# Attention in two halves of 64 tokens, in quadrants and row halves of the array

### Which function is being tuned?

```python
def _attn_ref(r, k, v, w, u):               # (4, 8, 768, 48): batch, heads, tokens, head size
    state = np.zeros((B, H, D, D))
    for t in range(S):
        kt, vt, rt = k[:, :, t], v[:, :, t], r[:, :, t]
        cur = np.einsum('bhd,bhe->bhde', u[None] * kt, vt)
        y[:, :, t] = np.einsum('bhd,bhde->bhe', rt, state + cur)
        state = w[None, :, :, None] * state + np.einsum('bhd,bhe->bhde', kt, vt)

def _moe_ref(x, w_in, w_out):               # 3072 x 384, 2048 hidden
    h = x @ w_in
    g = np.where(h >= 1, h, np.where(h <= -1, 0.0, (h + 1) ** 2 / 4))
    return g @ w_out

def _moe2_ref(x, expert_emb, tau, w1, w2):  # 8 experts, 1024 hidden
    logits = unit_rows(x) @ unit_rows(expert_emb).T / tau
    expert_idx, gate_w = argmax(logits), softmax(logits) at expert_idx
    out[mask_e] = gate_w[mask_e] * (relu(x[mask_e] @ w1[e]) @ w2[e])
```

### What was edited?

From the fifth tile on, a tile is handled as two halves of 64 tokens. Scores are taken within a half only (64 rows by 64 columns, two halves by odd and even heads); the state after the first half is kept in `half_state` and serves the second. The update is made per head and half, in 64 x 48 pieces. State products and masked-score products of y have 64 instead of 128 moving columns, the latter on 64 of the 128 rows. Everything lies in `a_ps[0]` and `a_ps[1]`, and both transposes go to `l_ps`: that of k before y, that of r after it. VectorE adds the update in two steps of two instructions. The code for loads, and of the first four tiles, changes only in semaphores' names.

```diff
+    sc_at = used[0] - H * P * 4
+    sc_half = again("sc_half", [P, H, HT], FP32, sc_at)
+    half_state = again("half_state", [P, HD], FP32, sc_at + H * HT * 4)
+    half_ident = again("half_ident", [P, HT], FP32, sc_at + H * HT * 4 + HD * 4)
+    half_mask = mask[:, :, 0:HT]
...
-        return tile_set(it).banks if it < B else (a_ps[0], l_ps)
+        return tile_set(it).banks if it < B else (a_ps[0], l_ps) if it == B else (l_ps, l_ps)
 
     def state_bank(it):
 
-        return h_ps[1] if it == 0 else first[it].banks[0] if it < B else l_ps
+        return h_ps[1] if it == 0 else first[it].banks[0]
+
+    def sc_tile(it):
+
+        return first[it].sc_m if it < B else sc_half
...
+    def half_scores(odd):
+
+        return a_ps[odd][:, 0:NPAIR * HT].rearrange("p (q t) -> p q t", q=NPAIR)
+
+    def half_update(half, odd):
+
+        return a_ps[half][DP * odd:DP * odd + DP, NPAIR * HT:NPAIR * (HT + D)].rearrange("p (q e) -> p q e", q=NPAIR)
+
+    def own_block(t, odd):
+
+        return t[DP * odd:DP * odd + DP].rearrange("p (q e) -> p q e", q=NPAIR)[:, :, D * odd:D * odd + D]
+
+    def half_y(half):
+
+        return a_ps[half][:, 0:KD * HT].rearrange("p (k t) -> p k t", k=KD)
...
+        def turned_r(it):
+            wait(act, "y_done", it - 1)
+            wait(act, "rt_done", it)
+            raises(act.activation(set_a.rT[:, :], turn_banks(it)[0][:, :], ACT.Copy), "rt_sb")
+
+        def turned_k(it):
+            wait(act, "sc_done", it - 1)
+            wait(act, "kt_done", it)
+            raises(act.activation(set_a.kT[:, :], turn_banks(it)[1][:, :], ACT.Copy), "kt_sb")
 
         def rows_y(it):
 
             c, b, a = it // B, it % B, tile_set(it)
             wait(act, "y_done", it)
             wait(act, "h_done", c - 2)
-            raises(act.activation(x0T[:, c % 2, 0, :, b * P:(b + 1) * P],
-                                  a.banks[1][:, 0:HD].rearrange("p (k t) -> p k t", k=KD), ACT.Copy), "x_hi")
+            if it < B:
+                last = act.activation(x0T[:, c % 2, 0, :, b * P:(b + 1) * P],
+                                      a.banks[1][:, 0:HD].rearrange("p (k t) -> p k t", k=KD), ACT.Copy)
+            else:
+                for half in range(2):
...
+                if attn and f % 4 == 2 and it + 1 < NTILE:
+                    turned_k(it + 1)
...
-                        turned_rk(it + 1)
+                        turned_r(it + 1)
...
+                wait(dve, "sc_done", it, odd + 1 if it < B else 2)
+                given = mask if it < B else half_mask
+                src = a.banks[odd][:, :].rearrange("p (h t) -> p h t", h=NPAIR) if it < B else half_scores(odd)
+                raises(dve.copy_predicated(sc_tile(it)[:, odd::2, :], given[:, :, :].bitcast(INT32), src), "masked")
...
-        def sum_state(it):
+        def add_update(it, half):
+
+            dst, src = (half_state, state[:, it % B]) if half == 0 else (sum_t, half_state)
             wait(dve, "u_done", it)
-            raises(dve.tensor_tensor(sum_t[:, :], state_bank(it)[:, 0:HD], state[:, it % B], ALU.add), "summed")
+            wait(dve, "sc_done", it)
+            if half:
+                wait(dve, "halved", it - B)
+            for odd in range(2):
+                last = dve.tensor_tensor(own_block(dst[:, :], odd), half_update(half, odd), own_block(src[:, :], odd), ALU.add)
+            raises(last, ("halved", "summed")[half])
...
+                    add_update(it, 0)
+                    if it + 1 < NTILE:
+                        scale_k(it + 1)
                     if it < LAST:
-                        sum_state(it)
+                        add_update(it, 1)
                     if it + 1 < NTILE:
                         scale_r(it + 1)
-                        scale_k(it + 1)
...
+        def turn_to(it, j):
+            src = (tile_set(it).rs, tile_set(it).ks)[j]
+            for pr in range(NPAIR):
+                last = pe.transpose(turn_banks(it)[j][:, pr * P:(pr + 1) * P], flat(src[:, 2 * pr:2 * pr + 2]), ident[:, :])
+            raises(last, ("rt_done", "kt_done")[j])
...
+        def turn_k(it):
+            wait(pe, "scaled", it - B)
+            wait(pe, "rt_sb", it - 1)
+            wait(pe, "kt_sb", it - 1)
+            logits_through(pe, it, 3)
+            if it == 2 * B + 1:
+                pe.wait_ge(e_step, 2 + NORM_STEPS + 6)
+            turn_to(it, 1)
+
+        def turn_r(it):
+            wait(pe, "r_scaled", it - B)
+            wait(pe, "kt_sb", it)
+            turn_to(it, 0)
...
+        def half_updates(it):
+
+            v, a = rkv[:, it % B, 2], set_a
             v_here(pe, it)
-            y = a.banks[1]
-
-            def strip(kk, s):
-                return y[s * HALF:(s + 1) * HALF, kk * P:(kk + 1) * P]
+            wait(pe, "scaled", it - B)
+            wait(pe, "rt_sb", it)
+            wait(pe, "x_lo", it - 1)
+            for pr in range(NPAIR):
+                for odd in range(2):
+                    for half in range(2 if it < LAST else 1):
+                        rows, h = half_rows(half), 2 * pr + odd
+                        last = pe.matmul(half_update(half, odd)[:, pr], a.ks[rows, h], v[rows, h], start=True, stop=True,
+                                         skip_group_check=True)
+            raises(last, "u_done")
+
+        def half_score(it):
+
+            a = set_a
+            wait(pe, "rt_sb", it)
+            wait(pe, "kt_sb", it)
+            for pr in range(NPAIR):
+                for half in range(2):
+                    cols = slice(pr * P + half * HT, pr * P + (half + 1) * HT)
+                    for odd in range(2):
+                        rows = slice(DP * odd, DP * odd + D)
+                        last = pe.matmul(half_scores(odd)[half_rows(half), pr], a.kT[rows, cols], a.rT[rows, cols],
+                                         start=True, stop=True, skip_group_check=True)
+                        if pr == NPAIR - 1 and half == 1:
+                            raises(last, "sc_done")
+
+        def half_ys(it):
+
+            b, a, sc = it % B, set_a, sc_tile(it)
+            v, rest = rkv[:, b, 2], vz[:, it % 2]
+            v_here(pe, it)
+
+            def strip(half, kk, s):
+                return half_y(half)[s * HALF:(s + 1) * HALF, kk]
 
             wait(pe, "vz_done", it)
             wait(pe, "masked", it)
-            if n:
-                wait(pe, "stated", it - B)
-                st = state[:, b].rearrange("p (q s e) -> p q s e", q=NPAIR, s=3)
+            wait(pe, "stated", it - B)
+            wait(pe, "halved", it - B)
+            if it < LAST:
+                wait(pe, "summed", it - B)
+            for half, src in enumerate((state[:, b], half_state[:, :])):
+                st = src.rearrange("p (q s e) -> p q s e", q=NPAIR, s=3)
                 for kk in range(2):
                     for s in range(4):
                         h = 4 * kk + s
-                        pe.matmul(strip(kk, s), st[:, h // 2, h % 2 * 2], a.rT[:, (h // 2) * P:(h // 2 + 1) * P],
+                        at = h // 2 * P + half * HT
+                        pe.matmul(strip(half, kk, s), st[:, h // 2, h % 2 * 2], a.rT[:, at:at + HT],
                                   start=(kk == 0), stop=False, skip_group_check=True)
                 for s in range(4):
-                    pe.matmul(strip(2, s), st[:, s, 1], a.rT[:, s * P:(s + 1) * P],
+                    at = s * P + half * HT
+                    pe.matmul(strip(half, 2, s), st[:, s, 1], a.rT[:, at:at + HT],
                               start=False, stop=False, skip_group_check=True)
             for kk in range(2):
                 for s in range(4):
                     h = 4 * kk + s
+                    for half in range(2):
+                        rows = half_rows(half)
+                        pe.matmul(strip(half, kk, s), v[rows, h, h % 2 * REST:h % 2 * REST + HALF], sc[rows, h],
+                                  start=False, stop=False, skip_group_check=True)
+            for odd in range(2):
+                for s in range(4):
+                    h = 2 * s + odd
+                    for half in range(2):
+                        rows = half_rows(half)
+                        last = pe.matmul(strip(half, 2, s), rest[rows, h], sc[rows, h],
+                                         start=False, stop=(odd == 1), skip_group_check=True)
+            raises(last, "y_done")
...
-                        scores(it)
-                        if it < LAST:
-                            update(it)
+                        half_updates(it)
+                        half_score(it)
                     if f % 4 == 2:
-                        make_y(it)
                         if it + 1 < NTILE:
-                            turn_rk(it + 1)
+                            turn_k(it + 1)
+                        half_ys(it)
+                        if it + 1 < NTILE:
+                            turn_r(it + 1)
```

More of the change, by code:

```diff
@@ L35 @@
 REST = D - HALF
+HT = P // 2
 class Track:
```

(105 more changed lines are left out.)

61 lines of the change are left out of this document (29 added, 32 removed).

### What did one profiled run look like?

The page is one execution under the profiler, slowest core; times in us unless marked ns, Lnnn a source line. Parts: engine busy times, 40 slices in busy tenths (PEclk is TensorE's granted clock), DMA queues, the critical chain, the costliest instruction groups (busy, mean ns, idle before and its releaser), DMA issues.

```text
span 734.8 us, 12584 instructions
## 1 busy us (share of the span) xinstructions
PE 720.2 (98%) x4947; PEld 606.2 (82%) x4948; DVE 408.1 (56%) x700; ACT 309.3 (42%) x537; POOL 118.3 (16%) x151
## 2 busy tenths in 40 slices
PE   5999999999999999999999999999999999999997
PEld 5778888888888888888888888888789899998986
DVE  6978786656557566665666555466454232323322
ACT  4567664444454344543455444656532211111120
POOL 7410013222112222212222210000041000000000
PEclk9999999999999999999999999999999999999999
DMA  9895121111121011211000000321202020202021
GB/s 157 210 215 105 28 55 48 30 33 33 34 76 30 4 33 33 76 34 33 11 38 7 1 1 1 129 87 45 98 35 86 1 87 1 87 0 86 2 84 46
DMA packets 88324, 40.43 MB, mean 55 GB/s; under 512 B 77113, under 2 KB 84929, under 8 KB 88257
## 3 DMA queue, kind: packets, MB, share of 16 engines
q1 hardware_dynamic: 86400, 34.61, 19.6%
q10 hardware_dynamic: 1856, 4.93, 1.8%
HBM read 30.10 MB, written 9.44 MB: 54 GB/s over the span
## 4 chain that ended last, share of the span: by engine, by line
PE 94%; SPq 3%; DVE 2%; issue 1%; DMA 0%; ACT 0%; DVEq 0%
PE x_ps L1019 27%; PE h_ps L1037 26%; PE a_ps L1714 14%; PE h_ps L1728 7%; PE x_ps L1728 7%; PE a_ps L885 3%; PE l_ps L902 2%; PE a_ps L924 2%; PE a_ps L873 2%; PE a_ps L937 1%; PE a_ps L932 1%; PE l_ps L873 1%; SPq L367 1%; SPq L347 1%; PE l_ps L954 1%
## 5 line engine op out<-in xcount | busy, mean ns | idle before, releaser
L1019 PE MATMUL x_ps<-g_p,wout_hi 128*128 128x512 f32 x576 | 182.6, 398 | 0.0
L1037 PE MATMUL h_ps<-x0T,win_hi 128*128 128x512 f32 x576 | 178.2, 391 | 0.9 <-DVE x0T L712 0.9
L569 ACT ACTIVATE above<-h_ps,minus_one 128x512 f32<-128x512 f32 x96 | 66.1, 688 | 165.6 <-DVE mid L808 165.1
L1037 PEld LDWEIGHTS h_ps<-x0T,win_hi 128*128 128x128 f32 x576 | 107.5, 188 | 23.6 <-DVE x0T L712 1.1
L1019 PEld LDWEIGHTS x_ps<-g_p,wout_hi 128*128 128x128 f32 x576 | 104.7, 188 | 21.8 <-issue 1.4
L808 DVE TENSOR_SCALAR mid<-h_ps 128x512 f32<-128x512 f32 x96 | 66.3, 690 | 90.6 <-PE h_ps L1037 90.2
L1019 PE MATMUL x_ps<-g_p,wout_lo 128*128 128x512 f32 x288 | 112.6, 391 | 0.0
L1037 PE MATMUL h_ps<-x0T,win_lo 128*128 128x512 f32 x288 | 112.1, 389 | 0.0
L820 DVE TENSOR_TENSOR mid<-mid,above 128x512 f32<-128x512 f32 x96 | 70.3, 732 | 70.6 <-ACT mid L570 70.6
L1714 PE MATMUL a_ps<-x0T,w_p 128*128 128x512 f32 x432 | 107.6, 395 | 0.9 <-issue 0.9
L1857 DVE SCALAR_TENSOR_TENSOR g_p<-a_ps,g_p 128x512 fp32r<-128x512 f32 x48 | 33.2, 692 | 129.6 <-ACT g_p L1641 129.6
(11 more groups left out here) (231 smaller groups left out, 699.4 us busy)
## 6 DMA issues: line engine op xcount, KB each, us to landing
xr<-xT_scratch SPq DMA_DIRECT2D x8, 768.0 KB, 4.9
rkv<-in_v SPq DMA_DIRECT2D x24, 192.0 KB, 3.1
xT_scratch<-xbuf ACTq DMA_DIRECT2D x6, 768.0 KB, 3.8
out<-acc SPq DMA_DIRECT2D x12, 384.0 KB, 2.7
rkv<-in_r SPq DMA_DIRECT2D x20, 192.0 KB, 3.7
rkv<-in_k SPq DMA_DIRECT2D x20, 192.0 KB, 3.8
win_raw<-in_moe_w_in SPq DMA_DIRECT2D x48, 64.0 KB, 3.5
wout_raw<-in_moe_w_out SPq DMA_DIRECT2D x4, 768.0 KB, 6.4
```

The lines of the kernel that those rows point to most:

```text
L569: raises(act.activation(above[:, f % 2], h_ps[f % 2][:, :], ACT.Relu, bias=minus_one[:, :]), "over")
L1019: last = pe.matmul(x_ps[kk][:, :], (wout_hi, wout_lo)[a][:, f, cols], g_p[:, at % NG, b], start=(f == 0 and n == 0), stop=(f == NF1 - 1 an ...
L1037: last = pe.matmul(h_ps[f % 2][:, :], (win_hi, win_lo)[a][:, f // QF, kk, cols], x0T[:, c % 2, b, kk], start=(kk == 0 and n == 0), stop=(k ...
```

### What were the times without the change?

| | |
|---|---|
| time, median of 3 | 737.3 us |
| profiled execution | 736.97 us, span 734.8 us |
| TensorE busy | 720.2 us (98%), x4947 |
| weight loads | 606.2 us (82%), x4948 |
| VectorE / ScalarE / GpSimd busy | 408.1 / 309.3 / 118.3 us |
| chain that ended last | PE 94%, SPq 3%, DVE 2% |
| granted TensorE clock | 0.999 |

### What happened to the run time?

The edit saved 1.1% of the run time.

The changed kernel took 729.7 us (median of 4 runs, 728.37 to 730.68) against 737.3 us: a ratio of 0.989 (95% interval 0.988 to 0.991), 7 to 9 us less. Forecast were 717 us and a range of 707 to 742.

The account below looks back on a forecast made before the run. TensorE was taken to bound the kernel; 1.2 us per tile for 16 tiles plus some 0.6 us in each of the last four gave 19 + 2 = 21 us, less about 1 us given back: 737 - 20 = 717 us, range 707 to 742.

Parts of the forecast that it names:

- That TensorE's queue bounds the kernel: Whole kernel: TensorE busy 98% of the span, chain on it for 94%; only time taken off its queue pays.
- Update and scores: Attention, per tile: with four quadrants at once, scores go from 1.09 to about 0.55 us, update from about 0.9 to 0.5.
- The feared issue limit of 27 ns per instruction: TensorE's attention instructions: sustained 27 ns each, 80 becoming 160 to 176; about 760 us, half effect 745; slower given 0.18.
- Masked and state products: Parts of y, per tile: masked-score products from 0.88 to about 0.6 us; state products unchanged, 24 of half length for 12.
- the rounding of the sum: Saving on TensorE: 1.2 us per tile for 16 tiles, entered in the total as 19 us.
- The last four tiles: Tiles without an update before, half of one now: some 0.6 us saved each, entered as 2 us.
- "VectorE and ScalarE have slack here": Split drains, copies and additions there, r's wait for copied k and chunk ends: give back only about 1 us.

### Why the direction was right and the size wrong

The kernel got faster by 7.6 us, and 20 were forecast; the time of 729.7 us lies inside the forecast range, but the upper end of that range stood for a limit of issue that is not there, so that this agreement bears out none of the reasoning. The main cause of the gain is that state update and scores, cut into 64-row, 64-column pieces, run in four quadrants of the array at once. That group takes 1.18 us per tile for 2.10 before, 0.92 us in 16 tiles or 14.7 us. It hangs on the order of issue: with the same pieces sent one quadrant after the other it takes 2.66 us and the kernel 750.0 us, slower than before the change; with only the two row halves in turn it takes 1.56 us and the kernel 735.0 us. Of this gain the waits for VectorE in the first chunk of 512 tokens (and 0.5 us in one later tile) take back 6.3 us. In the profiled runs the sum is 14.6 us in the first groups, 1.3 in the second groups and the last four tiles, 0.3 from an earlier start, less 6.3 of waits and 1.7 behind attention: 8.2 us, as measured.

Point by point:

- **That TensorE's queue bounds the kernel** held from the second chunk on: a plain tile went from 21.27 to 20.31 us, all of it in the queue. The step failed for the first chunk, where the four tiles take 86.15 us, and 86.12 with TensorE made slower by 5.9 us.
- **Update and scores** were put at 0.95 us less per tile, from rows that showed two row halves starting 10 ns apart. Measured 0.92 us (scores 1.09 to 0.59, update 0.91 to 0.50). Right, in mechanism and size.
- **The feared issue limit of 27 ns per instruction**, the way to 760 us, is not there: the 32 first masked products start within 0.27 us (209.64 to 209.91), 8.4 ns each. The Trainium skill, "TensorE: Matmul & The Clock Gate", section "Measured speedup vs the span model", gives about 4 ns per packed tile and lists packings that tile rows and columns together. This trace agrees on the packing by rows and columns, and differs on the step: starts lie 6.5 ns apart at the closest and 8.4 ns in the mean.
- **Masked and state products** (the parts of y) were put at 0.28 us less and no change. Masked products gave 0.20 us (0.99 to 0.79), state products took 0.13 us more (0.68 to 0.81), and the transposes, now on both sides of y, 0.94 for 0.85 us. With the idle time ahead of the group 0.08 us shorter, that leaves 2.54 for 2.60 us. This term of the sum was mis-sized by 0.22 us per tile, with the rounding of the sum 3.4 us in 16. The trace places part of it at the changes of shape: eight state products take 0.11 us when more of their kind follow and 0.23 us when those on 64 rows follow. No run took that apart, so it stays read and not shown.
- **The last four tiles** were put at 0.5 to 0.6 us less each. They gave nothing in their first group, 1.18 to 1.17 us: they had no update before, and the new one for the first half costs 0.39 us, what the scores saved. It is half the pieces for 0.39 of 0.50 us, since with one row half alone its instructions start in twos, every 58 ns, and not in fours. With 0.3 us gained in all, this is 1.7 us of the error.
- **"VectorE and ScalarE have slack here"** is the step that failed most; about 1 us was set aside for it. TensorE now stands still for 5.4 us behind k's scaling and the additions, in the four tiles of the first chunk and, for 0.5 us, in one later tile; held against a plain tile's group these five are 6.9 us longer, where the kernel before lost 0.6 us in one. There VectorE also splits both weight matrices, and it is busy for 80% of these tiles (69.0 of 86.15 us, as much as before), and spends another 13.6 us waiting for ScalarE's square. In the third of these tiles it begins the mask 4.5 us after TensorE's first attention group, as before the change, and 2.8 us after it in a plain tile. TensorE, for its part, is ready for its next group 1.0 us sooner than before. And VectorE's chain from mask to y grew: y used to need the mask only (1.36 us), and now the narrower mask (0.78 us) and after it two additions of 0.72 us with k's scaling of 0.56 us between them, 2.7 us in all:

```profile
80.17 1.36 DVE L688 COPY_PREDICATED sc_m<-mask,a_ps 128x512 f32<-128x512 int32 x2
```

(The row is the mask in the kernel before, third tile of that chunk.) The additions must be done, since they read the banks that y is written to.
- **The rest**, 1.7 us, appeared behind attention: attention's end on TensorE came 9.9 us earlier, the last matmul of all 9.4 and the end of the program 8.2 us. From that last matmul to the end the kernel before takes 4.1 us and each of the seven traces with the change 5.4; why stays open.

These terms make up the gap: 3.4 + 1.7 + 5.3 + 1.7, less the 0.3 us of the earlier start, is 11.8 us, of 20 forecast and 8.2 measured in the profiled runs.

That VectorE's queue with its waits for ScalarE, and not one dependency, paces the first chunk is what the runs bear out. Making TensorE slower again by 1.5 us per tile (one quadrant after the other) left the four tiles as long as they were, 86.12 us for 86.15, hid about 7 of its 27 us, and the waits all but disappeared. Taking the splitting of w_out, 1.9 us per tile, off VectorE brought the four tiles to 82.71 us, two of them from 21.4 and 21.9 to 20.5 and 20.6 us, and the kernel down by 3.8 us. Putting k's scaling into VectorE's own idle 0.77 us gave 2.5 us, and three tiles of that chunk became 0.5 us shorter while the wait moved on to y. Taking the wait for the additions off y, with k's scaling one addition earlier, left the four tiles at 85.91 us, and the transposes of the next tile still waited 4.7 us for VectorE. With GpSimd doing the splitting there was no gain at all (730.7 us): VectorE lost 7.1 of the 7.6 us it had been spared to instructions stretched beside GpSimd's, as one of 1.98 us that takes 0.68 elsewhere, and a stretch at the lower clock followed.

The first tile of that chunk kept its wait of 1.4 us when the splitting work was gone. Its trace tells why, though no run was made for it: there VectorE is in time, its mask begins 2.8 us after the start of the update as in a plain tile, but TensorE is early. The program has no output products of the MLP yet in this step, so that only 9 of the MLP's matmuls, 2.2 us, stand between the two groups of attention, and 18 of them, 4.2 us, in a plain tile. The kernel before waited for VectorE in the same tile, 0.6 us, and in none of the later ones.

### What carries over to other kernels?

When matmuls are cut into quadrants, the order of issue is the optimisation: neighbours in the queue should differ in rows and columns, and the same pieces in the wrong order can cost more than the whole ones. Count what the cut adds to the other engines in the stage where they are fullest, not on average: VectorE's share of 56% hid a chunk in which it was busy for 80% and its in-order queue, with its waits for ScalarE, needed 21.4 to 21.9 us per tile once TensorE needed only 20.3. Where a bank is shared by update, scores and output, every drain of it joins the chain ahead of the next matmul.

### What did the runs show of the hardware?

Small pieces overlap by columns as well as by rows, and each quadrant keeps a pace of its own. In the changed kernel the update's instructions start in fours, 6.5 ns apart, and a four follows the last after 58 ns; with the row halves in turn they start in twos 6.5 ns apart, in the middle of a row half again every 58 ns; with the quadrants in turn singly, every 58 to 59 ns, as long as one quadrant is alone. So what the order decides is how many pieces share one such step: 64 instructions took 1.09, 1.47 and 2.56 us. The 58 ns for 64 columns are a little more than half of the 110 ns at which loads of 128 columns repeat in the kernel before.

GpSimd's subtraction of 128x768 elements stretched a VectorE instruction running beside it from 0.68 to 1.98 us. The Trainium skill, "SBUF — State Buffer", section "SBUF: two separate sides", says that the port pair shared by VectorE and GpSimd is an exclusive lock, taken also by a VectorE instruction with two SBUF inputs against a GpSimd one that reads SBUF; the trace fits: VectorE's instruction, begun 0.40 us after GpSimd's, ended 0.55 us after GpSimd's had ended (37.96 and 37.41 us). It is so in all eight places, with 0.4 to 0.55 us from one end to the other, while VectorE instructions that read a bank of PSUM beside GpSimd's kept their time (0.68 us for the clamp).

Where TensorE stood still for 2.1 us at the first tile, in the profiled run with k scaled earlier, its granted clock fell: the mean of the stretch from 37 to 44 us is 0.84, where the changed kernel with its wait of 1.4 us has 1.00. Columns: the stretch, its length, busy time of PE, PEld, DVE, ACT, POOL, then the granted clock, DMA share and GB/s. First the changed kernel, then the one with k scaled earlier, then the one with GpSimd splitting the weights, where TensorE stood still for 2.0 us in two waits.

```profile
37.00:44.00 7.00, 5.44 (x132) 4.24 (x132) 6.08 (x14) 4.87 (x9) 1.01 (x2) 1.00 0.94 190
```

```profile
37.00:44.00 7.00, 4.88 (x115) 4.07 (x121) 6.31 (x13) 4.86 (x8) 0.76 (x1) 0.84 0.86 222
```

```profile
37.00:44.00 7.00, 5.00 (x125) 3.82 (x124) 6.08 (x13) 4.39 (x7) 0.43 (x2) 0.81 0.83 202
```

The length of one wait does not settle it: in the run without the low part of w_out the clock fell behind a wait of 1.5 us, ahead of the chunk, and with the wait for the additions taken off y TensorE stood still for 1.5 us at the first tile and kept 1.00.

Behind the wait of 2.1 us the state products run at the lower of the two clocks, 1.2 GHz, 16 of them in 0.40 us instead of 0.25:

```profile
41.81 0.65 PE L1050 MATMUL a_ps<-rT,state 128*32 128x64 f32 x16 [2.12 <-DVE sum_t L780]
42.21 0.47 PE L1054 MATMUL a_ps<-rT,state 128*32 128x64 f32 x8
```
